# Three batches of attention interleaved with the MLP, and MLP weights split once and streamed from DRAM

## The chip, the cores and the metric

The kernel runs on one core of a Trainium2 chip. The core has TensorE (PE in the profile; PEld is its weight load), VectorE (DVE), ScalarE (ACT), GpSimd (POOL) and SyncE (SP), which here issues all DMAs. Each engine works its own list in order and waits on semaphores. The metric is the time of one execution on the device in microseconds (us).

## The reference

All data are float32. Three parts follow one another on 4 batches of 576 tokens (2304 in all), with 8 heads of 64.

```python
# 1. attention, block causal (blocks of 64)
scores = 0.125 * q @ k.T                      # per batch and head, 576 x 576
scores = where(block_i >= block_j, scores, -1e9)
attn = exp(scores - max(scores)); attn /= sum(attn) + 1e-9
x = (attn @ v)                                # to 2304 tokens x 512
# 2. MLP with a quadratic gate
h = x @ w_in                                  # 512 x 2048
g = where(h >= 1, h, where(h <= -1, 0, (h + 1)**2 / 4))
x = g @ w_out                                 # 2048 x 512
# 3. soft mixture: 8 experts, 4 slots each
logits = x @ phi                              # 2304 x 32
d = softmax(logits, over tokens); slots = d.T @ x
slot_out[e] = max(slots[e] @ w1[e], 0) @ w2[e]    # 512 x 1024, 1024 x 512
out = softmax(logits, over slots) @ slot_out      # 2304 x 512
```

## The kernel before, in words

**Splits.** Products of parts 1 and 2 run in the fp32r type of TensorE. To keep precision an operand is split into a high part (a copy to fp32r) and a low part (value minus high part), and hi*hi + hi*lo + lo*hi are added up.

**Attention (lines 402 to 476 and their like on the other engines).** 32 heads are taken in 16 pairs. A pair has 6 steps (`BINS`), 96 steps in all. A step's scores (lines 420, 422) go to PSUM; VectorE takes the maxima (865), ScalarE the exponentials with their sums (702), VectorE inverts the sums (873, 875), GpSimd normalises the probabilities (1115). TensorE transposes them 11 steps later (436, `T_LAG`), ScalarE copies the transposed blocks out of PSUM (714), and TensorE multiplies by V 17 steps later (456, `V_LAG`). VectorE copies the result to `x` (881 to 884). Three buffers hold probabilities. For each head SyncE loads q and k twice (296), VectorE scales and splits (849, 850, 855), GpSimd subtracts k (1109) and a DMA copies the high part of q (310).

**MLP (lines 479 to 518).** It begins after the last scores; the transposes and products of the last pairs are drained between its first steps (`drain_of`). There are 8 units of 288 tokens, each with 16 steps, one per chunk of 128 hidden features. `first(i)` makes h of a chunk: 4 blocks of the inner dimension, 3 matmuls each, 288 columns. Two PSUM banks (4, 5) take turns. ScalarE makes relu(h/2 + 1/2) (750), VectorE squares it with a clip at 1 (922) and takes the maximum with h in PSUM (927), ScalarE makes the high part (757), VectorE the low part (931). `second(i)`, two steps later (`LAG`), multiplies by the second weights, feature-major: 4 blocks of the output, 3 matmuls each, 288 columns, into banks 0 to 3. All 16 chunks of weights are loaded (326), split by ScalarE (744) and VectorE (892, 911), and stay in SBUF for all units.

**Beside the MLP**, in steps 2 to 9 of the next unit, TensorE does the logits of the unit (529, 537), transposes y to token-major form (553), transposes the weights of the dispatch (560) and adds to the slots (568).

**End.** After the last unit come its own logits and slots, layer 1 of the experts (581), layer 2 (611), the combination (690) and the stores (396). Expert weights are 32 MiB: ten tiles of 2 MiB (353) go where the MLP's weights and x were, two of them from the end of the last unit but one, the others as pairs of chunks are used for the last time; layer 2's other six tiles come in quarters (363), each after a part of layer 1 has freed its place.

SyncE issues its DMAs in one order written in the code, and a wait in that list holds all DMAs behind it.

```python
T_LAG = 2 * NB - 1                       # 11 steps from scores to transposes
V_LAG = T_LAG + NB                       # 17 steps to the product with V
LAG = 2
for step in range(STEPS): attention_step(step)          # lines 627, 628 on TensorE
for i in range(MLP_STEPS + LAG):                        # line 629
    if i < MLP_STEPS: first(i)
    if before is not None: attention_step(before)       # drain of the last pairs
    if i >= LAG: second(i - LAG)
```

Of the kernel before, what the change touches and what calls it, by code (L numbers as in the profile page):

```python
# [11 lines left out]
P = 128  # L12
# [10 lines left out]
def build(nc, qk, v_main, v_tail, w_mlp, phi, w1, w2, out):  # L23
# [11 lines left out]
    U = S // 2  # L35
    UNITS = TOKENS // U
    TT = U // 3
    NT = 3 * UNITS
# [3 lines left out]
    EFC = EF // P  # L42
    pe, act, dve, pool, sp = nc.tensor, nc.scalar, nc.vector, nc.gpsimd, nc.sync

    with ExitStack() as ctx:
# [18 lines left out]
        l_tok = place("l_tok", [TT, NT, SLOTS])  # L64
        d_tok = place("d_tok", [TT, 3, SLOTS])
        slot_acc = place("slot_acc", [TT, DM])
        part = place("part", [P, U])
        exp_all = place("exp_all", [P, U])
        small = place("small", [P, 64])
        XH_AT = at[0]  # L70
        x_hi = place("x_hi", [P, 2, DC, U], F32R)
# [6 lines left out]
        YT_AT = at[0]  # L78
        y_t = place("y_t", [P, DC, U])
        masks = place("masks", [P, two_s + 64], F32, YT_AT)  # L80
        YTOK_AT = at[0]
        y_tok = place("y_tok", [TT, 3, DM])
        at[0] += 512
        X_AT = at[0]
        x = place("x", [P, UNITS, DC, U])
        x_lo = place("x_lo", [P, UNITS, DC, U], F32R, X_AT)
        W_AT = at[0]
        W_STEP = 8192
        w_raw, w_lo, w_hi = [], [], []
        for f in range(FF):  # L90
            w_raw.append(place(f"w_raw{f}", [P, 2, DM], F32, W_AT + f * W_STEP))
            w_lo.append(place(f"w_lo{f}", [P, 2, DM], F32R, W_AT + f * W_STEP))
            w_hi.append(place(f"w_hi{f}", [P, 2, DM], F32R, W_AT + f * W_STEP + W_STEP // 2))
        assert W_AT + FF * W_STEP <= SBUF_TOP


        EARLY = 3
        N_PROB, N_QK = 3, 4
# [3 lines left out]
        HEAD_W = 1280  # L102
        P_OFF = [0, 128, 384, 768]
        at[0] = XH_AT
        qk_raw = [place(f"qk_raw{i}", [P, QK_W]) for i in range(2)]
        assert at[0] <= G_AT + 512
        at[0] = YT_AT + 4 * QK_W
        v_sb = [place(f"v_sb{i}", [P, KB, 2, D]) for i in range(2)]
        stats = place("stats", [P, 2, 9])
        rsum = place("rsum", [P, N_PROB, 9])  # L110
        inv = place("inv", [P, N_PROB, 9])
        assert at[0] <= X_AT
        at[0] = W_AT + EARLY * W_STEP
        qk_1 = [place(f"qk_1{i}", [P, QK_W], F32R) for i in range(N_QK)]
        qk_2 = [place(f"qk_2{i}", [P, QK_W], F32R) for i in range(N_QK)]
        prob = [None] * N_PROB
        for p in range(pairs - N_PROB, pairs):
            prob[p % N_PROB] = place(f"prob{p % N_PROB}", [P, 2 * HEAD_W + S])
        prob_t = [place(f"prob_t{i}", [P, 2 * HEAD_W + KB * P]) for i in range(2)]
        assert at[0] <= W_AT + FF * W_STEP  # L120


        tile_at = [X_AT - 512, X_AT - 512 + 16384] + [W_AT + 2 * k * W_STEP for k in range(8)]
# [9 lines left out]

        W2_EARLY = {}
        for k, (e, q) in enumerate([(2, 0), (3, 0), (2, 1)]):
            offset = (XH_AT, XH_AT + 4096, tile_at[1] + 16384)[k]
            W2_EARLY[e, q] = place(f"w2_early{k}", [P, 2, DM], F32, offset)
        h_sb = [place(f"h_sb{g}", [P, EF], F32, G_AT + 4096 * g) for g in range(2)]
        y2_sb = [place(f"y2_sb{g}", [P, DM], F32, YT_AT + 2048 * g) for g in range(2)]
        so_r = place("so_r", [P, DM], F32R, YTOK_AT)  # L140
        slot_in = place("slot_in", [TT, DM], F32, YTOK_AT + 2048)
        st_sb = place("st_sb", [P, DC, SLOTS], F32, YTOK_AT + 4096)
        rs = place("rs", [TT, 2, NT], F32, YTOK_AT + 4608)
        c_at = tile_at[6]
        c4 = place("c4", [TT, NT, 4, SLOTS], F32, c_at)
# [9 lines left out]
        T4_LOW = BANK - 2 * P  # L155
        T4_AT = 3 * BANK - T4_LOW
        BINS = [[(0, 3, 0)], [(1, 3, BANK)], [(0, 1, 2 * BANK), (None, 4, T4_AT)],
                [(0, 2, 0), (0, 0, 384)], [(1, 2, BANK), (1, 0, BANK + 384)], [(1, 1, 2 * BANK)]]
        NB = len(BINS)
        NSTAT = sum(len(items) for items in BINS)  # L160
        STAT = {item[:2]: n for n, item in enumerate(item for items in BINS for item in items)}
        keys_of = lambda t: P * (t + 1) if t < 4 else S
        prob_at = lambda hd, t: 2 * HEAD_W if t == 4 else HEAD_W * hd + P_OFF[t]
        BLOCKS = [(hd, t, kb) for hd in range(2) for kb in range(4) for t in range(kb, 4)]
        T_COL = {(hd, kb): P * BLOCKS.index((hd, kb, kb)) for hd in range(2) for kb in range(4)}
        BLOCKS += [(None, 4, kb) for kb in range(KB)]
        N_FILL = -(-len(BLOCKS) // 4)
        Q_CUT = 2 * P
        RANGES = [(0, Q_CUT, 7, 0), (Q_CUT, T4, 7, 0), (T4, S, 7, T4 - Q_CUT)]
        PV = [[(0, 0)], [(0, 1)], [(1, 0)], [(1, 1), (1, 2)], [(1, 3), (2, 0), (2, 1)], [(2, 2), (2, 3), (2, 4)]]  # L170
        NORMALISE_AT = {0: [(0, 3), (0, 2), (0, 0), (0, 1)], 3: [(1, 3), (1, 2), (1, 0), (1, 1), (None, 4)]}


        T_LAG = 2 * NB - 1
        V_LAG = T_LAG + NB
        STEPS = NB * pairs
        DRAIN_TO = STEPS + V_LAG + 2
        PHI_FROM = 30
        W_EVERY, W_LOAD_AT, W_SPLIT_AT = 30, 5, 17
        LAG = 2  # L180
        AHEAD = 5
        MLP_STEPS = UNITS * FF

        def drain_of(i):

            if i == 0:
                return None, None
# [1021 lines left out]
```

## Time and profile before

| | |
|---|---|
| time, 3 runs | 728.6 us median (727.87, 728.6, 730.4) |
| profiled execution | 729.39 us, span 728.2 us |
| TensorE busy | 681.6 us (94%), 5134 matmuls |
| VectorE, ScalarE, GpSimd busy | 416.5 (57%), 316.6 (43%), 155.7 (21%) |
| DMA | 77.48 MB, mean 106 GB/s |
| mean granted TensorE clock | 0.97 |

The span runs from the first to the last instruction; the time of the execution has 1.2 us more around it. A matmul's busy time holds its whole way through the array, so that neighbours overlap; what a matmul costs in a stream is the distance from its start to the next one's.

### The profile page before, as it was taken

The numbers are of one execution on the slowest core, as the hardware profiler recorded it, in microseconds if no ns is written. First come the engines' busy times: TensorE is split into PE (matmuls) and PEld (weight loads), VectorE is DVE, ScalarE is ACT, GpSimd is POOL, SyncE is SP. The second block draws the span as 40 slices with busy tenths as digits, with TensorE's granted clock in tenths as the row PEclk, the third lists the DMA queues.
The fourth block names the chain that finished last, engine by engine and source line by source line (L and its number), as shares of the span: only waits on it lengthen the run. The fifth ranks groups of instructions, "written<-read, shape, count | busy, mean of one in ns | idle before, by whom it ended". The sixth has DMA issues, their size and how long they took to land.

```text
span 728.2 us, 13436 instructions
## 1 busy us (share of the span) xinstructions
PE 681.6 (94%) x5134; PEld 582.8 (80%) x5134; DVE 416.5 (57%) x862; ACT 316.6 (43%) x762; POOL 155.7 (21%) x221
## 2 busy tenths in 40 slices
PE   3599999999989999999999999999999999997976
PEld 2476776676778999999999999999999999993322
DVE  5888989989555664445445455445445445444314
ACT  4567767777654443333323333333333333322102
POOL 4688878768470000000000000000000000000000
PEclk9699999999999999999999999999999999997995
DMA  7748766785242200000000000000000017787966
GB/s 182 198 110 199 186 162 162 182 189 127 74 165 85 105 1 2 1 1 1 1 1 1 1 1 1 1 1 2 1 1 1 1 40 302 275 314 313 326 281 259
DMA packets 21696, 77.48 MB, mean 106 GB/s; under 512 B 3712, under 2 KB 4736, under 8 KB 20352
## 3 DMA queue, kind: packets, MB, share of 16 engines
q1 hardware_dynamic: 21632, 76.62, 34.1%
q8 instruction: 41, 0.67, 0.4%
q14 instruction: 23, 0.19, 0.1%
HBM read 66.65 MB, written 4.72 MB: 98 GB/s over the span
## 4 chain that ended last, share of the span: by engine, by line
PE 79%; DMA 8%; DVE 6%; issue 2%; ACT 2%; SPq 2%; DVEq 0%; ACTq 0%
PE banks L493 10%; PE banks L512 9%; PE banks L495 9%; PE banks L494 9%; PE banks L514 9%; PE banks L513 9%; PE banks L456 5%; PE banks L420 4%; DMA qk<-qk 4%; PE banks L436 4%; PE banks L422 3%; PE banks L581 2%; DMA w_sb<-w 2%; DVE stats L865 2%; DMA qk_raw<-qk 1%
## 5 line engine op out<-in xcount | busy, mean ns | idle before, releaser
L493 PE MATMUL banks<-x_hi,w_hi 128*128 128x288 f32 x512 | 155.2, 303 | 0.5 <-DVE w_lo L892 0.4
L512 PE MATMUL banks<-g_hi,w_hi 128*128 128x288 f32 x512 | 152.4, 298 | 0.0
L514 PE MATMUL banks<-g_hi,w_lo 128*128 128x288 f32 x512 | 151.2, 295 | 0.0
L494 PE MATMUL banks<-x_lo,w_hi 128*128 128x288 f32 x512 | 151.1, 295 | 0.0
L495 PE MATMUL banks<-x_hi,w_lo 128*128 128x288 f32 x512 | 150.8, 295 | 0.0
L513 PE MATMUL banks<-g_lo,w_hi 128*128 128x288 f32 x512 | 150.5, 294 | 0.0
L922 DVE SCALAR_TENSOR_TENSOR g_a<-g_a 128x288 f32<-128x288 f32 x128 | 58.7, 459 | 145.3 <-ACT g_a L750 144.8
L750 ACT ACTIVATE g_a<-banks,small 128x288 f32<-128x288 f32 x128 | 64.0, 500 | 144.1 <-PE banks L495 144.1
L757 ACT ACTIVATE g_hi<-g_full 128x288 fp32r<-128x288 f32 x128 | 56.8, 444 | 121.9 <-DVE g_full L927 121.9
L493 PEld LDWEIGHTS banks<-x_hi,w_hi 128*128 128x128 f32 x512 | 96.1, 188 | 13.0 <-issue 11.6
L1115 POOL TENSOR_SCALAR prob<-prob,inv 128x512 f32<-128x512 f32 (+2 forms) x144 | 98.5, 701 | 34.7 <-DVE inv L875 32.3
L931 DVE TENSOR_TENSOR g_lo<-g_full,g_hi 128x288 fp32r<-128x288 f32 x128 | 59.0, 461 | 70.2 <-ACT g_hi L757 70.2
L512 PEld LDWEIGHTS banks<-g_hi,w_hi 128*128 128x128 f32 x512 | 96.4, 188 | 1.6 <-issue 1.5
L513 PEld LDWEIGHTS banks<-g_lo,w_hi 128*128 128x128 f32 x512 | 96.3, 188 | 0.0
L495 PEld LDWEIGHTS banks<-x_hi,w_lo 128*128 128x128 f32 x512 | 96.2, 188 | 0.0
L494 PEld LDWEIGHTS banks<-x_lo,w_hi 128*128 128x128 f32 x512 | 96.2, 188 | 0.0
L514 PEld LDWEIGHTS banks<-g_hi,w_lo 128*128 128x128 f32 x512 | 96.1, 188 | 0.0
L702 ACT ACTIVATE prob<-banks,stats 128x512 f32<-128x512 f32 (+2 forms) x144 | 78.3, 548 | 38.5 <-DVE stats L865 37.4
L420 PE MATMUL banks<-qk 128*128 128x512 f32 (+2 forms) x192 | 70.4, 377 | 24.0 <-DMA qk<-qk 13.9
L420 PEld LDWEIGHTS banks<-qk 128*128 128x128 f32 x192 | 39.3, 205 | 46.7 <-DMA qk<-qk 22.6
L865 DVE TENSOR_REDUCE stats<-banks 128x1 f32<-128x512 f32 (+2 forms) x144 | 68.7, 514 | 8.2 <-PE banks L422 6.5
L714 ACT ACTIVATE prob_t<-banks 128x512 f32<-128x512 f32 (+1 forms) x112 | 59.7, 548 | 31.0 <-PE banks L436 30.7
(112 smaller groups left out, 831.9 us busy)
## 6 DMA issues: line engine op xcount, KB each, us to landing
w_sb<-w SPq DMA_DIRECT2D x10, 2048.0 KB, 8.4
qk_raw<-qk SPq DMA_DIRECT2D x64, 304.0 KB, 4.6
w_sb<-w SPq DMA_DIRECT2D x21, 512.0 KB, 10.4
w_raw<-w_mlp SPq DMA_DIRECT2D x16, 512.0 KB, 5.2
qk<-qk SPq DMA_DIRECT2D x32, 160.0 KB, 4.2
out<-o_sb SPq DMA_DIRECT2D x18, 256.0 KB, 3.1
v_sb<-v_main SPq DMA_DIRECT2D x16, 256.0 KB, 4.6
w_early<-w SPq DMA_DIRECT2D x3, 512.0 KB, 12.7
```

The source lines that it names most:

```text
L420: pe.matmul(flat[:, c + k0:c + k1], one[:, P * t:P * t + P], one[:, K_AT + k0:K_AT + k1], start=(h == of[0]), stop=False)
L493: pe.matmul(o, wh, xh, start=(c == 0), stop=False)
L494: pe.matmul(o, wh, xl, start=False, stop=False)
L495: mm = pe.matmul(o, wl, xh, start=False, stop=(c == DC - 1))
L512: pe.matmul(o, wh, gh, start=(f == 0), stop=False)
L513: pe.matmul(o, wh, gl, start=False, stop=False)
L514: mm = pe.matmul(o, wl, gh, start=False, stop=(f == FF - 1))
L702: act.activation(prob[b][:, o:o + keys_of(t)], flat[:, at_:at_ + keys_of(t)], ACT.Exp, bias=stats[:, p % 2, c:c + 1], scale=1.0, accum_out ...
L714: act.activation(prob_t[p % 2][0:rows, BANK * i:BANK * i + width], bank[0:rows, b, 0:width], ACT.Copy).then_inc(s_pt, 1)
L750: act.activation(g_a[:, i % 2, :], bank[:, 4 + i % 2, 0:U], ACT.Relu, bias=half, scale=0.5).then_inc(s_ga, 1)
L865: dve.tensor_reduce(stats[:, p % 2, c:c + 1], flat[:, at_:at_ + keys_of(t)], AX.X, ALU.max, negate=True).then_inc(s_max, 1)
L1115: pool.tensor_scalar(v, v, inv[:, b, c:c + 1], 1.0, ALU.mult, ALU.mult).then_inc(s_norm, 1)
```

## The change

The units, the order, the weights and the second product change together.

- **Ticks.** All engines walk one list of ticks. A pair has three phases instead of six steps: query tiles 0 and 2 of both heads, tile 1 with the joint tail tile, tile 3. The 12 phases of the first batch take one tick each (ticks 0 to 11). The MLP starts at tick 14: `first(i)` is in tick 14 + 2i, `second(i)` in tick 19 + 2i. The phases of batch 2 are in ticks 12 to 38 (7 ticks per pair), those of batches 3 and 4 in ticks 72 to 133 (8 per pair). Transposes come 2 or 3 ticks after the scores (`TU`), the product with V 1 or 2 ticks after those (`PV`). Two buffers hold probabilities instead of three.
- **Banks.** h has one bank (7), y three (4 to 6), scores two (0, 1; before the MLP also 6, 7). Everything else takes turns in banks 2 and 3 (2 to 5 before the MLP).
- **MLP.** 6 units of 384 tokens, 96 steps. `first` has 384 columns. `second` is token-major: the gate's output is the stationary operand, the weights move, 512 columns, 3 blocks of tokens, 3 matmuls each. y comes out token-major and is transposed to feature-major for the logits.
- **Gate.** ScalarE makes w = relu(h/4 + 1/4), which frees the bank; VectorE makes min(w, 1/2)*w and max(w - 1/4, that), both from SBUF; the factor 4 is in the split.
- **x** is kept as high and low parts in a ring of 1152 tokens. ScalarE copies the high part out of PSUM, VectorE subtracts.
- **Weights.** Chunks 0, 4, 8, 12 stay in SBUF. The other 12 pass through four slots. In unit 0 a chunk is loaded raw, split by ScalarE and GpSimd (VectorE before), and SyncE writes both parts to a scratch tensor in DRAM; later units load both parts from there.
- **Expert weights.** Tiles 0 to 3 are loaded from tick 146 on, 4 and 5 during the last unit, 8 at its last first product, 6, 7 and 9 after it. Two early quarters instead of three.

```diff
+        N_RING = 4
+        HOME = list(range(0, FF, 4))
+        STREAM = [f for f in range(FF) if f not in HOME]
+        slot_of = lambda f: HOME.index(f) if f in HOME else len(HOME) + STREAM.index(f) % N_RING
+        w_scr = nc.dram_tensor("w_scr", (FF, 2, P, 2 * DM), F32, kind="Internal").ap()
...
+        PRO_PHASES = 12
+        M0 = PRO_PHASES + 2
+        first_tick = lambda i: M0 + 2 * i
+        second_tick = lambda i: M0 + 2 * (i + LAG) + 1
+            if a < PRO_PHASES:
+                SC.append(a)
+            elif a < 2 * PRO_PHASES:
+                SC.append(PRO_PHASES + round((a - PRO_PHASES) * 7 / 3))
+            else:
+                SC.append(M0 + 58 + (a - 2 * PRO_PHASES) * 8 // 3)
+            TU.append(SC[a] + (2 if a < PRO_PHASES else 3))
+            PV.append(TU[a] + (1 if a < PRO_PHASES else 2))
+        split_w_at = {M0 + 2 * f - 5: f for f in range(FF)}
...
+            def load_raw(f):                                   # SyncE
+                s = slot_of(f)
+                if f not in HOME and STREAM.index(f) >= N_RING:
+                    n = STREAM.index(f)
+                    sp.wait_ge(s_y, Y_USED(STREAM[n - N_RING]))
+                    sp.wait_ge(s_keep[n % N_RING], 32 * (n // N_RING))
+                sp.dma_start(raw_slot[s][:].rearrange("p a n -> p (a n)"), w_mlp[f]).then_inc(s_w[s], 16)
+            def keep_split(f):
+                sp.wait_ge(s_wlo, f + 1)
+                for half, src in enumerate((lo_slot, hi_slot)):
+                    src = src[slot_of(f)][:].rearrange("p a n -> p (a n)").bitcast(F32)
+                    sp.dma_start(w_scr[f, half], src).then_inc(s_keep[slot_of(f) - len(HOME)], 16)
...
+                    if n >= N_RING:
+                        loads_at[second_tick(FF * u + STREAM[n - N_RING])] = (u, f)
+                    elif u:
+                        loads_at[second_tick(FF * (u - 1) + STREAM[n - N_RING])] = (u, f)
+            keep_at = {t + 1: f for t, f in split_w_at.items() if f in STREAM}
+            first_raw = [0, 1, 2, 3, 4, 5, 8, 12]
...
+                for j in range(NJ):                            # TensorE, second(i)
+                    o = bank[:, 4 + j, :]
+                    gh, gl = g_hi[:, i % 3, P * j:P * j + P], g_lo[:, i % 3, P * j:P * j + P]
+                    pe.matmul(o, gh, wh, start=(f == 0), stop=False)
+                    pe.matmul(o, gh, wl, start=False, stop=False)
+                    mm = pe.matmul(o, gl, wh, start=False, stop=(f == FF - 1))
...
+            for t in range(TICKS):                             # TensorE
+                if t >= M0:
+                    i, odd = divmod(t - M0, 2)
+                    if not odd and i < MLP_STEPS:
+                        first(i)                               # waits s_ga >= i (the gate of i - 1 has read bank 7)
+                    if odd and i >= LAG:
+                        second(i - LAG)
+                if t < M0 and t in scores_at:
+                    scores(scores_at[t])
+                for a, i in fills_at.get(t, []):
+                    transposes(a, i)
+                if t >= M0 and t in scores_at:
+                    scores(scores_at[t])
+                if t in pv_at:
+                    times_v(pv_at[t])
...
+            for t in range(TICKS):                             # ScalarE
+                if t >= M0:
+                    i, odd = divmod(t - M0, 2)
+                    if i < MLP_STEPS and not odd:
+                        gate(i)
+                    if i < MLP_STEPS and odd:
+                        split_g(i)
+                for a, i in fills_at.get(t, []):
+                    copy_fill(a, i)
+                if t >= M0 and t in scores_at:
+                    exps(scores_at[t])
+                if t in pv_at:
+                    copy_x(pv_at[t])
+                if t in split_w_at:
+                    split_w(split_w_at[t])
...
-                dve.scalar_tensor_tensor(out=a, in0=a, scalar=1.0, in1=a, op0=ALU.min,
-                                         op1=ALU.mult).then_inc(s_gv, 1)
-                dve.tensor_tensor(g, bank[:, 4 + i % 2, 0:U], a, ALU.max).then_inc(s_gv, 1)
+                dve.scalar_tensor_tensor(out=g, in0=w, scalar=0.5, in1=w, op0=ALU.min,
+                                         op1=ALU.mult).then_inc(s_gv, 1)
+                dve.scalar_tensor_tensor(out=g, in0=w, scalar=0.25, in1=g, op0=ALU.subtract,
+                                         op1=ALU.max).then_inc(s_gv, 1)
...
+            def split_w_lo(f):                                 # GpSimd
+                s = slot_of(f)
+                pool.wait_ge(s_whi, f + 1)
+                pool.tensor_tensor(lo_slot[s][:], raw_slot[s][:], hi_slot[s][:].bitcast(F32),
+                                   ALU.subtract).then_inc(s_wlo, 1)
...
+        TILE_ORDER = [0, 1, 2, 3, 4, 5, 8, 6, 7, 9]
+            expert_at = {PV[PHASES - 1] + 8 + 8 * n: n for n in range(4)}
```

## Rows read from the trace of the kernel before

**Rows 1.** Busy us (instructions) by stage; granted clock, DMA share, GB/s
```profile
core 0: us, PE busy (x) PEld busy (x) DVE busy (x) ACT busy (x) POOL busy (x), PEclk, DMA share, GB/s
...
9.20:56.07 46.87, 34.44 (x191) 27.22 (x191) 38.61 (x70) 25.44 (x79) 31.14 (x33) 0.82 0.68 168
56.07:198.00 141.93, 136.15 (x1134) 99.90 (x1131) 122.12 (x244) 104.84 (x309) 106.50 (x135) 1.00 0.65 157
198.00:270.40 72.40, 69.56 (x557) 61.72 (x556) 41.96 (x75) 35.03 (x62) 13.28 (x45) 1.00 0.27 99
270.40:657.50 387.10, 387.10 (x2906) 372.48 (x2904) 184.80 (x417) 133.15 (x286) 0.00 (x0) 1.00 0.12 46
657.50:728.20 70.70, 54.38 (x358) 21.46 (x357) 24.52 (x43) 12.60 (x24) 0.00 (x0) 0.81 0.76 296
```

**Rows 2.** Chain of waits, shares of the span by engine
```profile
PE 79%; DMA 8%; DVE 6%; issue 2%; ACT 2%; SPq 2%; DVEq 0%; ACTq 0%
```

**Rows 3.** TensorE in order of time, one MLP step: start, us, line
```profile
340.01 0.29 PE L493 MATMUL banks<-x_hi,w_hi 128*128 128x288 f32 x1
...
341.61 0.30 PE L512 MATMUL banks<-g_hi,w_hi 128*128 128x288 f32 x1
```

**Rows 4.** Chain in order of time, MLP: the same place of two units
```profile
332.06 0.62 PE banks L529 x8
...
387.37 0.62 PE banks L529 x8
```

**Rows 5.** TensorE in order of time, one pair of heads
```profile
150.54 0.50 PE L420 MATMUL banks<-qk 128*128 128x512 f32 x1
150.88 0.39 PE L422 MATMUL banks<-qk 128*128 128x512 f32 x1
151.11 0.60 PE L436 MATMUL banks<-ident,prob 128*128 128x128 f32 x4
...
157.00 0.34 PE L422 MATMUL banks<-qk 128*128 128x384 f32 x1
157.18 0.22 PE L420 MATMUL banks<-qk 128*128 128x128 f32 x1
...
161.66 0.50 PE L420 MATMUL banks<-qk 128*128 128x512 f32 x1
```

**Rows 6.** TensorE in order of time: first scores of pairs 1 and 5
```profile
9.21 0.80 PE L420 MATMUL banks<-qk 128*128 128x512 f32 x1 [9.21 <-DMA qk<-qk]
...
56.07 0.50 PE L420 MATMUL banks<-qk 128*128 128x512 f32 x1
```

**Rows 7.** Busy time by stretch at the end, columns as in Rows 1
```profile
668.00:674.00 6.00, 5.62 (x29) 2.18 (x33) 3.79 (x7) 0.84 (x1) 0.00 (x0) 0.50 0.38 153
...
680.00:700.00 20.00, 19.68 (x182) 8.18 (x178) 6.83 (x10) 3.42 (x6) 0.00 (x0) 1.00 0.98 389
```

**Rows 8.** Line 326, the raw weight loads of 512 KB
```profile
DMA to landing us min/median/max: 3.5/5.2/8.7
```

**Rows 9.** DMA issues: count, KB each, median us to landing
```profile
w_sb<-w SPq DMA_DIRECT2D x10, 2048.0 KB, 8.4
```

**Rows 10.** Groups by form: busy us, mean ns of one, idle before
```profile
L1109 POOL TENSOR_TENSOR qk<-qk_raw,qk 64x576 fp32r<-64x576 f32 x32 | 47.0, 1469 | 23.4 <-DVE qk L850 21.5
...
L702 ACT ACTIVATE prob<-banks,stats 128x384 f32<-128x384 f32 x32 | 18.6, 581 | 17.9 <-DVE stats L865 17.9
...
L865 DVE TENSOR_REDUCE stats<-banks 128x1 f32<-128x384 f32 x32 | 17.7, 552 | 1.1 <-PE banks L422 0.7
...
L744 ACT ACTIVATE w_hi<-w_raw 128x1024 fp32r<-128x1024 f32 x13 | 13.5, 1047 | 0.0
```

**Rows 11.** Line 855, the subtraction of q: duration ns min/median/max
```profile
L855 DVE SCALAR_TENSOR_TENSOR qk<-qk_raw,qk x32: 821/1268/1528, 6.9 to 181.0; 64x640 fp32r<-64x640 f32 x32
```

**Rows 12.** Chain in order of time, the end
```profile
669.50 16.23 PE banks L581 x128
...
706.88 2.42 PE banks L611 x16
```

More of the change, by code:

```diff
@@ new lines, in build @@
+        fill_tick = lambda a, i: TU[a] + (1 if i == 2 and a >= PRO_PHASES else 0)
+        scores_at = {SC[a]: a for a in range(PHASES)}
+        inverse_at = {SC[a] + 1: a for a in range(PHASES)}
+        pv_at = {PV[a]: a for a in range(PHASES)}
+        fills_at = {}
+        for a in range(PHASES):
+            for i in range(len(FILLS_OF[a % 3])):
+                fills_at.setdefault(fill_tick(a, i), []).append((a, i))
+        split_at, split_q_at = {}, {}
+        for h in range(2, heads):
+            t = SC[3 * (h // 2 - 1) + h % 2]
+            split_at[t] = h
+            split_q_at[t + 1] = h
@@ L199, in build, with score_col @@
+        for j in range(NJ):
+            hold_next(("turn_y", last, j), (0, 1, 2, 3))
+        for name in ("part", "sum", "turn_d", "slots"):
+            hold_next((name, last), (0, 1, 2, 3))
+        def score_col(a, g, c):
+            return BANK * bank_of["scores", a, g] + c - GROUPS[a % 3][g][0][2]
         s_masks, s_zero, s_band, s_diag = sem("s_masks"), sem("s_zero"), sem("s_band"), sem("s_diag")
@@ L430, in transposes @@
+            def transposes(a, i):
+                blocks, b = FILLS_OF[a % 3][i], bank_of["fill", a, i]
+                pe.wait_ge(s_norm, max(NORMED[a, hd, t] for hd, t, _ in blocks))
+                if a == 0 and i == 0:
                     pe.wait_ge(s_diag, DIAG_IDENT)
-                if fill_before[p, i] is not None:
-                    pe.wait_ge(s_pt, COPIED(*fill_before[p, i]))
+                for key in before["fill", a, i]:
+                    pe.wait_ge(*drained(key))
                 for k, (hd, t, kb) in enumerate(blocks):
@@ new lines, in times_v @@
+                pe.wait_ge(s_pt, max(COPIED[a, i] for i in range(len(FILLS_OF[r]))))
+                for key in before["pv", a]:
+                    pe.wait_ge(*drained(key))
+                steps = len(PV_OF[r][0])
+                for n in range(steps):
+                    for hd in range(2):
+                        blk, off, w, c, kb = PV_OF[r][hd][n]
+                        src = P * blk + off
+                        mm = pe.matmul(bank[64 * hd:64 * hd + 64, b, c:c + w], v_sb[p % 2][:, kb, hd, :],
+                                       prob_t[a % 2][:, src:src + w], start=(kb == 0),
+                                       stop=(n == steps - 1), skip_group_check=True)
@@ L653, in pe_program @@
+            for j in range(NJ):
+                side_turn_y(last, j)
             side_partial(last)
[L654 to L655 removed]
             side_logits(last)
[L657 removed]
             side_turn_d(last)
@@ L713, in copy_fill @@
+            def copy_fill(a, i):
+                blocks, b = FILLS_OF[a % 3][i], bank_of["fill", a, i]
+                rows, w = (P if blocks[0][2] < 4 else 64), P * len(blocks)
+                act.wait_ge(s_turn, TURNED[a, i])
+                if a >= 2 and i == 0:
+                    act.wait_ge(s_pv, PV_DONE(a - 2))
+                if a < 2 and i == 0:
                     act.wait_ge(s_zero, ZERO_ALL)
-                act.activation(prob_t[p % 2][0:rows, BANK * i:BANK * i + width], bank[0:rows, b, 0:width],
+                act.activation(prob_t[a % 2][0:rows, BANK * i:BANK * i + w], bank[0:rows, b, 0:w],
@@ L820, in act_program @@
+            for j in range(NJ):
+                side_turn_y(last, j)
             side_logits(last)
-            side_turn_y(last, 2)
             act.wait_ge(s_row, 2)
```

1030 lines of the change are left out of this document (484 added, 546 removed).

## The prediction

> **What bounds the kernel now.** I read the busy time by stage first, then TensorE's own rows in the two long stages, then the chain of waits at both ends. [Rows 1] cut the span of 728.2 us at five points that the code sets: the first scores at 9.2, the scores of the fifth head pair at 56.07, the first product of the MLP at 198, its second unit, its last product at 657.5. The reader is to see that TensorE is busy for 387.10 of 387.10 us in the MLP, 136.15 of 141.93 in the attention, and only 34.44 of 46.87 in the first four pairs, and that VectorE is near its limit in the attention (122.12 of 141.93). The chain [rows 2] says the same: TensorE holds 79% of it, and the rest is DMA and VectorE, at the start and the end.
>
> So the kernel is a sum of TensorE's stretches. In the MLP two 288-wide matmuls start 133.3 ns apart (twelve from 340.01 to 341.61, [rows 3]), so a step of 24 takes 3.20 us. A unit repeats after 55.31 us [rows 4]: 16 steps are 51.2, and 4.1 go to the work beside it (logits, transposes, slots). In the attention one pair of heads follows another after 11.12 us (150.54 to 161.66) where TensorE issues without a gap [rows 5]. Wherever the period is longer, something else was late.
>
> **The change part by part.** *MLP.* 128 steps of 24 matmuls become 96 steps of 12 with 384 columns and 9 with 512. The columns are the same (884,736); only the cost per instruction falls. A 512-wide score matmul is followed after 0.23 us and a 384-wide one after 0.18 [rows 5], that is 13 ns over the 213 and 160 that the columns take at one per 2.4 GHz cycle, as with 288 (133.3 against 120). I take 173.3 and 226.7 ns: 12 x 173.3 + 9 x 226.7 = 4.12 us per step, 395.5 us in 96, against 409.6: 14 us less. Taken as read, 0.18 and 0.23 give 406, the upper end; the columns alone would be 369, the lower. The Trainium skill (TensorE: Matmul & The Clock Gate, section on the back-to-back issue gap) gives only about 2.5 ns over the columns per matmul; by that figure 1,056 fewer instructions would save 3 us and not 14. The trace has 13 ns at every width it shows, so the sum stays with the rows.
>
> *Work beside the MLP.* Six units instead of eight, each with 12 transposes as before, and logits a third wider: 4.1 grows to about 4.4 us (5.5 if all of it grew by a third). Five lie inside the MLP, 22 us against 7 x 4.1 = 29.
>
> *Attention.* Blocks, scores and products are the same in number of columns; 28 products with V per pair instead of 22 bring at most six starts, each of two passes, at the 13 ns above: 0.2 us, 2 us in all, the upper end. I keep 11.1 us per pair. Twelve pairs now run inside the MLP's ticks: 133 us of TensorE, no longer bound by VectorE, which in 3.5 steps and a pair has 122.12 / 12.8 = 9.5 us [rows 1], 3.5 x 3 x 0.55 = 5.8 and 1.5 for the inversions, 17 in 25.5.
>
> *Start.* The first four pairs run in 12 ticks with transposes two and products three ticks behind their scores, so all 44 us of four pairs are done by tick 14; before, TensorE was busy 34 us up to 56.07 at a granted clock of 0.82. The fifth pair started at 56.07 after 9.21 [rows 6]; this was set by DMA and VectorE. Now eight raw weight loads of 512 KB go through the same queue in ticks 0 to 7 (DMA was at 0.68 there, [rows 1]; at the 389 GB/s of [rows 7] 1.35 us each, 11 us), VectorE gets three inversions per pair and the subtraction of x, and GpSimd begins to split weights at tick 9. I take 12.5 to 13 us per pair, tick 12 at 61 and the first MLP product at 68 us (62 with the old pace, 78 if each load delays its pair in full).
>
> *Weights.* They no longer fit. Four of 16 chunks stay; twelve pass through four slots. In units 1 to 5 a chunk comes back as two loads of 512 KB when its slot's last product is done, and is needed four ticks, 8.2 us, later. A 512 KB load landed after 5.2 us in the median [rows 8], a 2 MB one after 8.4 [rows 9]; two of 512 KB lie between, about 6 us. The cover is 2 us; I price this at nothing, and at 60 times the excess where it is gone.
>
> Unit 0 is different. From chunk 6 on the raw load waits for the slot, in the same tick in which ScalarE's queue holds the chunk's split. Each ring turn is: load 5.2, with the write-back of the chunk before it in the same queue (up to 2.7 us per MB) say 5.8; ScalarE's split 1.05 [rows 10]; the subtraction, which moves from VectorE to GpSimd, 1024 elements at the 1469 ns per 576 of [rows 10], 2.6; then SyncE, which waits for that subtraction to issue the write-back (two issues, 0.9) before it reaches the next raw load; semaphores 0.7. Together 11.1 us per chunk. Between chunk 6 and chunk 15 that is 7 turns and 6.6 us until the last split: 84 us. TensorE's own work from the second product of step 1 to the first product of step 14 is ten steps (41.2) and 2.8 pairs (31.4), 72.6 us. And behind the waiting split stand ScalarE's gate of the next step and the copies of transposed probabilities: the product with V in the tick after (ticks 22, 24, 33, 36, 38) waits for such a copy. Followed tick by tick this puts step 14 at 91: a stall of 18 us (0 if loads land in 3.5 us and queue behind nothing; 46 at 8.7 us, the slowest of [rows 8], and one wait of GpSimd per turn).
>
> *Other waits.* Only banks 2 and 3 are left for fills, products and one score group. Where two fills follow the scores of query tile 1 they wait for its exponentials (2.5 us after the scores: 0.55 maximum, 0.58 exponential per 384 columns, [rows 10]): 4 us in ticks 14 to 21, 0.6 us per pair in batches 3 and 4 (5). For queues that wait on each other, 4 more. The single bank for the first product costs nothing: its relu needs 0.6 us, and the second product of another step, 2.04 us, lies between. Sum of the stalls 31 us (10 to 65).
>
> Against this stands how GpSimd shares memory with VectorE. The same subtraction of q took 821 ns at its shortest and 1268 in the median [rows 11], so a neighbour costs it 0.4 us. The Trainium skill (SBUF — State Buffer, section on the two separate sides) says that a GpSimd instruction and a VectorE one with two SBUF inputs take a port pair in turn, each for its whole length. All three VectorE instructions of the new gate have two SBUF inputs, and in unit 0 GpSimd has 2.6 us pieces. By that rule the median above is explained, and the ring's turn grows; this is the third case below.
>
> *End.* Before, from the last product at 657.50 to the end 70.7 us, bound by DMA: layer 1 at 669.50, the last weights at 706.88 [rows 12], that is 49.4 us in which some 16 MB came (296 GB/s over the stage, [rows 1], less 4.7 MB of output). Now seven tiles (14.7 MB) are there at the MLP's end; 18.9 MB are left, at 389 GB/s [rows 7] 48.5 us, and 2 to land. The queue has work until layer 1 frees slots, so the dip between 668 and 674 (153 GB/s, [rows 7]) goes. The chain beside it gets 3 us longer but stays under the DMA. I take 72 (69 to 77).
>
> **The sum.** 68 + 395.5 + 133 + 22 + 31 = 649.5 for the last product (657.5 before), + 72 = 721.5 of span. The profiled execution took 729.39, 1.2 over its span, and the median is 728.6, 0.8 below that execution: 722.7, or 722 on the scale of the median.
>
> **Rivals.** (1) *As summed*, 722: 38 us go (MLP 14, beside it 7, waits in the attention 17), 31 come back as stalls inside the MLP, 18 of them in unit 0, and 1 at the end. Chance 0.45, own range 710 to 735.
>
> (2) *The ring is hidden.* Loads land near 3.5 us, and TensorE always has a fill or score ahead: stalls 10, time 701. For it: the attention loses only 5.8 us in 141.93 today [rows 1]. Against it: there the lag is 11 and 17 steps, here 3 and 5 ticks. Chance 0.20.
>
> (3) *The ring sets unit 0, slower than before.* Load, ScalarE, GpSimd, SyncE are one loop with no slack. It decides from 12 us per turn: the 6 us between 722 and 728 are spread over 7 turns. At 14.7 (load 8.7, ScalarE 1.05, GpSimd 2.6 and a wait behind one 1.47 us piece, SyncE 0.9) the loop takes 113 us instead of 84, the time is 722 + 28 = 750; at 13, 736. I price the case at 745. For it: GpSimd was 75% busy in the attention [rows 1] and gets the splits on top; against it, waiting engines leave GpSimd free just then. Chance 0.27.
>
> (4) *The stream is late* in units 1 to 5: if two loads need 8.7 us instead of 6, 60 chunks x 0.5 = 30 us, 753. The loads of [rows 8, 9] speak against it. Chance 0.08.
>
> **How the numbers follow.** A difference under 0.3% (2.2 us) is no change that a measurement of this kernel can tell. Case 1 is split 0.7 faster, 0.2 same, 0.1 slower; with case 2 faster is 0.51, same 0.09, slower 0.40. The range is 700 to 752: it takes in case 2's centre and most of case 3.
>
> **What would show it.** Two first-product matmuls 173 ns apart and a full step of 4.12 us in a stretch without attention; the first MLP matmul near 68 us; in unit 0 ScalarE's split waiting for the raw load's DMA in six ticks and TensorE idle about 18 us up to step 14; almost no idle TensorE after it; the last product near 650 us and 72 us behind it. The prediction is wrong in its first step if TensorE's spacing is above 13 ns over the columns, in its main one if chunks 6 to 15 come faster than 9 or slower than 12 us apart, and in its bound if TensorE waits for stream loads in units 1 to 5.

## The result, and the profile after

The changed kernel takes 776.0 us (median of 4 runs, 773.99 to 776.54) against 728.5 us before on the same chip (4 runs): ratio 1.064, 95% interval 1.0615 to 1.067. It is slower, and outside the range of 700 to 752. The forecast was 722.

By stage, in the windows view (columns as in [rows 1]): from the first scores to the first MLP product, to the logits of the first unit, to those of the last unit, to the end.

```profile
core 0: us, PE busy (x) PEld busy (x) DVE busy (x) ACT busy (x) POOL busy (x), PEclk, DMA share, GB/s
9.13:92.70 83.57, 56.41 (x412) 46.11 (x412) 47.01 (x111) 40.41 (x127) 41.67 (x49) 0.80 0.60 159
92.70:274.00 181.30, 140.07 (x867) 120.79 (x871) 95.99 (x156) 72.79 (x170) 76.27 (x94) 0.89 0.51 167
274.00:704.00 430.00, 423.67 (x2589) 365.49 (x2588) 235.00 (x469) 172.55 (x422) 75.96 (x86) 1.00 0.57 195
704.00:772.80 68.80, 51.44 (x339) 18.92 (x339) 22.93 (x42) 10.87 (x21) 0.00 (x0) 0.86 0.87 351
```

The last two rows are as forecast: TensorE is busy for 424 of 430 us at clock 1.00, and the end takes 69. The loss is in the first two, where no engine is near its limit and TensorE idles 27 and 41 us. Its clock is below 1.00 there, and the busy time itself is longer by that. The chain of waits says the same; against [rows 2] TensorE has gone from 79% to 57%:

```profile
PE 57%; DVE 13%; DMA 7%; issue 4%; ACT 4%; SPq 2%; POOL 2%; ACTq 0%; DVEq 0%; POOLq 0%
```

In the undisturbed part, TensorE in order of time (as [rows 3]): one MLP step starts at 626.16, the next at 630.35. Inside it the products of 384 columns come 0.17 to 0.18 us apart and those of 512 columns 0.23.

```profile
626.16 0.33 PE L593 MATMUL banks<-x_hi,w_hi 128*128 128x384 f32 x1
...
628.27 0.39 PE L613 MATMUL banks<-w_hi,g_hi 128*128 128x512 f32 x1
...
630.35 0.33 PE L593 MATMUL banks<-x_hi,w_hi 128*128 128x384 f32 x1
```

ScalarE in order of time, in the first unit. Line 840 is the split of a raw weight chunk, 846 the gate, 853 the gate's high part, 817 the copy of transposed probabilities; in brackets is what the engine waited for.

```profile
132.83 1.06 ACT L840 ACTIVATE w_hi<-w_raw 128x1024 fp32r<-128x1024 f32 x1 [5.93 <-DMA w_raw<-w_mlp]
133.79 0.56 ACT L846 ACTIVATE g_a<-banks,small 128x384 f32<-128x384 f32 x1
...
137.35 0.52 ACT L853 ACTIVATE g_hi<-g_full 128x384 fp32r<-128x384 f32 x1
147.12 1.06 ACT L840 ACTIVATE w_hi<-w_raw 128x1024 fp32r<-128x1024 f32 x1 [9.25 <-DMA w_raw<-w_mlp]
148.09 0.56 ACT L846 ACTIVATE g_a<-banks,small 128x384 f32<-128x384 f32 x1
148.55 1.07 ACT L817 ACTIVATE prob_t<-banks 128x512 f32<-128x512 f32 x2
```

SyncE's issue of the load for which the second of these splits stands (chunk 7), and of the next load (chunk 9):

```profile
140.98 0.82 SPq L406 DMA_DIRECT2D w_raw<-w_mlp  x1
...
155.43 0.33 SPq L406 DMA_DIRECT2D w_raw<-w_mlp  x1
```

And TensorE's product with V (line 570), which needs the copies of line 817:

```profile
134.98 1.98 PE L570 MATMUL banks<-prob_t,v_sb 128*64 128x128 f32 x16 [7.31 <-ACT prob_t L817]
...
149.28 1.98 PE L570 MATMUL banks<-prob_t,v_sb 128*64 128x256 f32 x12 [5.41 <-ACT prob_t L817]
```

The reader is to see the order: ScalarE arrives at the split at 137.9, the load is issued only at 140.98 (a second product ended at about 139.97 and freed its slot), and the gate and the copies behind the split run from 148.09 on. TensorE stands until they have run. Over the whole stage the view of line 840 sums ScalarE's waits, and the view of waits TensorE's (us, times, longest):

```profile
L840 ACT ACTIVATE w_hi<-w_raw x16: 1047/1060/1092, 71.3 to 235.0; 128x1024 fp32r<-128x1024 f32 x16
its engine sat idle before it (us, times) until:
  DMA w_raw<-w_mlp: 37.9, 6
```
```profile
PE banks L570 <- ACT prob_t L817: 27.9, 6, 7.5
```

The start: VectorE in order of time, with x's low part (975, 978), the next head's q and k split (937) and the maxima (955).

```profile
52.55 0.43 DVE L975 TENSOR_TENSOR x_lo<-banks,x_hi 128x256 fp32r<-128x256 f32 x1 [4.18 <-ACT x_hi L829]
52.89 0.48 DVE L937 TENSOR_SCALAR qk<-qk_raw 128x640 fp32r<-128x640 f32 x1
...
57.80 0.29 DVE L978 TENSOR_TENSOR x_lo<-banks,x_hi 128x128 fp32r<-128x128 f32 x1 [2.33 <-ACT x_hi L833]
...
59.11 0.49 DVE L937 TENSOR_SCALAR qk<-qk_raw 128x640 fp32r<-128x640 f32 x1
```

Both splits of q and k stand behind a wait for ScalarE's copy of x. TensorE then waits for the copy of that head's q, which is issued after the split: its scores came at 64.72, with 4.62 us of idle time in front.

### The profile page after: what moved, and what is told of

It is laid out like the page before. It is cut to its first block, busy times and chain, and to the rows that moved or that the text cites. A ratio compares the mean times of both kernels' runs of the same rounds, so it can differ in the third digit from the quotient of the medians.

```text
span 772.8 us, 11689 instructions
## 1 busy us (share of the span) xinstructions
PE 671.6 (87%) x4202; PEld 551.3 (71%) x4202; DVE 405.5 (52%) x791; ACT 302.1 (39%) x741; POOL 198.6 (26%) x237
## 4 chain that ended last, share of the span: by engine, by line
PE 57%; DVE 13%; DMA 7%; issue 4%; ACT 4%; SPq 2%; POOL 2%; ACTq 0%; DVEq 0%; POOLq 0%
PE banks L593 7%; PE banks L613 7%; PE banks L595 7%; PE banks L594 7%; PE banks L615 7%; PE banks L614 7%; DMA w_raw<-w_mlp 4%; PE banks L570 4%; DVE g_full L991 3%; PE banks L552 3%; DVE stats L955 3%; PE banks L684 2%; DVE inv L963 2%; DMA w_sb<-w 2%; ACT prob L805 2%
## 5 line engine op out<-in xcount | busy, mean ns | idle before, releaser
L991 DVE SCALAR_TENSOR_TENSOR g_full<-g_a 128x384 f32<-128x384 f32 x96 | 77.0, 802 | 156.8 <-ACT g_a L846 155.9
L593 PE MATMUL banks<-x_hi,w_hi 128*128 128x384 f32 x384 | 135.9, 354 | 1.0 <-issue 1.0
L595 PE MATMUL banks<-x_hi,w_lo 128*128 128x384 f32 x384 | 130.1, 339 | 0.0
L594 PE MATMUL banks<-x_lo,w_hi 128*128 128x384 f32 x384 | 129.6, 338 | 0.0
L1190 POOL TENSOR_SCALAR prob<-prob,inv 128x384 f32<-128x384 f32 (+2 forms) x144 | 100.2, 712 | 113.2 <-DVE inv L965 113.2
L613 PE MATMUL banks<-w_hi,g_hi 128*128 128x512 f32 x288 | 119.6, 415 | 0.0
L614 PE MATMUL banks<-w_lo,g_hi 128*128 128x512 f32 x288 | 115.4, 401 | 0.0
L615 PE MATMUL banks<-w_hi,g_lo 128*128 128x512 f32 x288 | 115.4, 401 | 0.0
L805 ACT ACTIVATE prob<-banks,stats 128x384 f32<-128x384 f32 (+2 forms) x144 | 77.7, 549 | 77.1 <-DVE stats L955 54.1
L955 DVE TENSOR_REDUCE stats<-banks 128x1 f32<-128x384 f32 (+2 forms) x144 | 66.3, 512 | 65.2 <-PE banks L524 64.8
L570 PE MATMUL banks<-prob_t,v_sb 128*64 128x128 f32 (+2 forms) x896 | 62.2, 288 | 32.1 <-ACT prob_t L817 27.9
L595 PEld LDWEIGHTS banks<-x_hi,w_lo 128*128 128x128 f32 x384 | 72.6, 189 | 0.0
```

The source lines that it names most:

```text
L570: mm = pe.matmul(bank[64 * hd:64 * hd + 64, b, c:c + w], v_sb[p % 2][:, kb, hd, :], prob_t[a % 2][:, src:src + w], start=(kb == 0), stop=( ...
L593: pe.matmul(o, wh, xh, start=(c == 0), stop=False)
L594: pe.matmul(o, wh, xl, start=False, stop=False)
L595: mm = pe.matmul(o, wl, xh, start=False, stop=(c == DC - 1))
L613: pe.matmul(o, gh, wh, start=(f == 0), stop=False)
L614: pe.matmul(o, gh, wl, start=False, stop=False)
```

## The experiments

Theories: **A**, the start is a loop through VectorE's order (split of q and k behind x's low part, behind ScalarE's copy, behind its exponentials). **B**, GpSimd's weight pieces hold up VectorE's gate. **C**, ScalarE stands at a raw load issued in its own tick. **Ring**, the third case of the forecast: the parts of a ring turn are too long in themselves. **D**, the raw loads of the first ticks slow those of q and k. Times are medians; ratios are to the kernel before on the same chip, and differences in us between kernels are differences of ratios times 728.5. "First" is the start of the first MLP product, "logits" that of the first unit's logits (line 641), both from the profile; that is one execution, in c1 5 us and in c7 4 us above the median, in c8 2 us below it. "Split later" counts from the changed kernel. In the expectations the first, second and third run are e1, e2 (on VectorE) and e3, the sixth is c2, the tenth c3, and c7's base is c5. Their 161 us for unit 0 end at a point before the logits that is not on record; only the differences can be compared with the last column.

| kernel | us | ratio, 95% interval | first | logits | between |
|---|---|---|---|---|---|
| changed | 776.0 | 1.064 (1.0615 to 1.067) | 92.7 | 274.0 | 181.3 |
| e1 q, k split ahead of x | 760.8 | 1.047 (1.0436 to 1.0497) | 81.0 | 256.7 | 175.7 |
| e2 low halves on VectorE | 768.1 | 1.057 (1.0547 to 1.0593) | 93.1 | 268.1 | 175.0 |
| e2 low halves in eight | 775.2 | 1.067 (1.0602 to 1.0737) | 94.9 | 275.8 | 180.9 |
| e3 weight split 2 ticks later | 740.7 | 1.021 (1.0177 to 1.0234) | 92.1 | 239.5 | 147.4 |
| e6 weight split 1 tick later | 739.1 | 1.018 (1.0152 to 1.0198) | 93.2 | 235.5 | 142.3 |
| e5 copies to DRAM 4 ticks later | 775.7 | 1.068 (1.065 to 1.0711) | 93.9 | 275.1 | 181.2 |
| e4 first raw loads later | 771.7 | 1.063 (1.06 to 1.0661) | 90.2 | 269.9 | 179.7 |
| c1 = e1 + e3 | 721.6 | 0.995 (0.9925 to 0.998) | 79.1 | 224.7 | 145.6 |
| c2 = c1 + e2 on VectorE | 718.0 | 0.988 (0.9848 to 0.9916) | 80.4 | 218.6 | 138.2 |
| c3 = c2 + x split next tick | 716.0 | 0.985 (0.9825 to 0.9871) | 80.1 | 216.0 | 135.9 |
| c4 = c2, split 3 ticks later | 723.3 | 0.995 (0.9934 to 0.9972) | 79.4 | 221.9 | 142.5 |
| c5 = c3, split 1 tick later | 721.3 | 0.990 (0.9866 to 0.9942) | 79.5 | 218.7 | 139.2 |
| c6 = c5 + first raw loads later | 721.2 | 0.990 (0.9838 to 0.9958) | 77.4 | 217.9 | 140.5 |
| c7 = c5, little normalising | 719.8 | 0.989 (0.9833 to 0.9945) | 83.9 | 220.0 | 136.1 |
| c8 = c3 + first raw loads later | 712.7 | 0.980 (0.9777 to 0.9827) | 73.6 | 208.4 | 134.8 |

**The order on VectorE (e1).**

```diff
                 if t in inverse_at:
                     inverses(inverse_at[t])
-                if t in pv_at:
-                    split_x(pv_at[t])
                 if t in split_q_at:
                     split_q(split_q_at[t])
                 if t in split_at:
                     split(split_at[t])
+                if t in pv_at:
+                    split_x(pv_at[t])
```

> One edit: in VectorE's list of a tick the next pair's q and k are split before the low part of x is taken, instead of behind it. If the late start (first MLP product at 92.7 us instead of 68) is a loop through VectorE's order (split behind the x split, which waits for ScalarE's copy, which stands behind the exponentials): first product at 68 to 78, time 752 to 762, unit 0 as long as it was (161 us). If the eight raw weight loads beside the attention's loads set the start: first product stays at 88 to 93, time 772 to 777.

The first product comes 11.7 us earlier, the time falls by 13. A is shown, for about half of the 25 us by which the first product was late (81.0 where 68 to 78 was expected).

**GpSimd beside the gate (e2, two ways).**

```diff
-                pool.tensor_tensor(lo_slot[s][:], raw_slot[s][:], hi_slot[s][:].bitcast(F32),
+                dve.tensor_tensor(lo_slot[s][:], raw_slot[s][:], hi_slot[s][:].bitcast(F32),
                                    ALU.subtract).then_inc(s_wlo, 1)      # at the end of the same tick
```

> One edit: the low halves of the MLP weights (16 pieces of 128x1024, 2.37 us each on GpSimd) are taken by VectorE at the end of the same tick. If GpSimd's pieces hold VectorE's gate up (gate 4.07 us at worst, 0.56 median, 2 to 4 us each time on the chain): no gate over 1 us, unit 0 from 161 to 140-148, time 755 to 763. If the ring alone sets unit 0: it gains 6 turns x 1.3 us, time 766 to 770. If VectorE's own list is what is full in unit 0, it gets 16 x 1.1 us more: no gain or slower, 776 to 790.

```diff
+                for n in range(8):
+                    k = (slice(None), n // 4, slice(P * (n % 4), P * (n % 4) + P))
+                    mm = pool.tensor_tensor(lo_slot[s][k], raw_slot[s][k], hi_slot[s][k].bitcast(F32), ALU.subtract)
+                mm.then_inc(s_wlo, 1)
```

> The changed kernel with one edit: GpSimd takes each low half in eight instructions of 128x128 instead of one of 128x1024. If a VectorE instruction with two inputs in SBUF stands until the GpSimd instruction under way is done, the gate's worst falls from 4.06 us to under 1.5 and the time by 3 to 8 us (768 to 773). If the gate is slow for another reason (both engines taking turns at a finer grain): worst stays at 3 to 4 us, time 774 to 782 by the extra issues.

In the changed kernel one gate on VectorE (line 991, 0.56 us in the median) and GpSimd's two instructions beside it read:

```profile
118.21 4.05 DVE L991 SCALAR_TENSOR_TENSOR g_full<-g_a 128x384 f32<-128x384 f32 x1 [0.23 <-ACT g_a L846]
```
```profile
118.06 1.43 POOL L1181 TENSOR_TENSOR qk<-qk_raw,qk 64x576 fp32r<-64x576 f32 x1 [2.69 <-DVE qk L938]
119.46 2.39 POOL L1195 TENSOR_TENSOR w_lo<-w_raw,w_hi 128x1024 fp32r<-128x1024 f32 x1
```

The gate ends at 122.26, 0.41 us after both GpSimd instructions. Eleven gates of the unit take more than 1 us at line 991 (1.83 to 4.05). With the pieces on VectorE (1.2 to 1.6 us each) the worst is 1.79, and the time falls by 5; 768.1 lies in the range given to a shorter ring turn (766 to 770) and not in the gate's (755 to 763). In eight pieces only two are over 1 us, so the length of GpSimd's instruction sets most of these waits. But one of the two takes 3.60: it stood beside the 1.43 us instruction and six pieces that followed each other without a gap. The eight pieces take some 4.0 us where one took 2.39, and the time does not fall (775.2 where 768 to 773 was expected). B is a real wait. Moving the pieces to VectorE is worth about 5 us in both pairs that differ by it (changed and e2, c1 and c2); what the gate's wait alone is worth is not shown.

**ScalarE at the load (e3, e6), and SyncE's copies (e5).**

```diff
-        split_w_at = {M0 + 2 * f - 5: f for f in range(FF)}
+        split_w_at = {M0 + 2 * f - 3: f for f in range(FF)}      # e3; - 4 in e6
-            keep_at = {t + 1: f for t, f in split_w_at.items() if f in STREAM}
+            keep_at = {t + 5: f for t, f in split_w_at.items() if f in STREAM}      # e5 alone
```

> One edit: in unit 0 the split of a weight chunk (ScalarE's high half, GpSimd's low half, SyncE's copy to DRAM) stands two ticks later in all three lists, 3 ticks ahead of its first product instead of 5. If the loss is that ScalarE stands at a load issued in its own tick (37.9 us of waits, 6 times) and holds gate and exponentials behind it: unit 0 from 161 to 135-148, time 750 to 763. If the turn of the ring itself sets unit 0 (11.1 us for 8.2 us of room), the wait only moves to TensorE: 770 to 785.

> The changed kernel with the weight split of unit 0 one tick later (4 ticks ahead of its first product; 5 in the changed kernel, 3 in the third run). If ScalarE stands at a load that is issued in its own tick, a tick (2 to 6 us in this stage) of distance takes most of it: six waits of 6.3 us on average lose 2 to 4 us each, time 750 to 764. If the gain of the third run came from less GpSimd work beside the gate at the same time, one tick shifts that as well as two: 740 to 746.

> The changed kernel with one edit: only SyncE's copies of a split chunk to DRAM stand 4 ticks later in its list; the splits of ScalarE and GpSimd stay. If the loads were late because SyncE stood at these copies: unit 0 shorter by 10 to 30 us, time 746 to 766. If it is ScalarE that stands at the load, wherever the copies are: 772 to 778.

The first edit moves ScalarE's split, GpSimd's subtraction and SyncE's copy together, since all three lists follow `split_w_at`. This is the largest cause. One tick gives 34 us, two give 32, and both times lie below their expected ranges (from 750 up). The time of e6 is in fact nearer the range of its rival, less GpSimd work beside the gate (740 to 746); the traces decide. In e3 GpSimd still holds the gate up (ten times over 1 us at line 991, 4.05 at worst), ScalarE waits for no load, and the stage is 33.9 us shorter. In e6 the hold-up falls on the gate's last subtraction instead (line 1000, ten times 2.3 to 4.1 us). And e2 and c2, both without GpSimd's pieces, differ by the edits of e1 and e3: 50 us, of which e1 alone gave 13.

In e6 ScalarE in order of time, at the place of the 9.25 us wait:

```profile
140.37 1.06 ACT L840 ACTIVATE w_hi<-w_raw 128x1024 fp32r<-128x1024 f32 x1 [0.85 <-DMA w_raw<-w_mlp]
```

and the stage from its first product to the first unit's logits, with TensorE's waits for the copies in it:

```profile
core 0: us, PE busy (x) PEld busy (x) DVE busy (x) ACT busy (x) POOL busy (x), PEclk, DMA share, GB/s
93.20:235.50 142.30, 130.24 (x863) 113.49 (x863) 99.87 (x156) 73.42 (x170) 79.61 (x94) 0.98 0.64 212
```
```profile
PE banks L570 <- ACT prob_t L817: 1.9, 3, 1.2
```

ScalarE has five waits of 0.8 to 1.8 us left of six with 37.9 in all, and TensorE's waits for the copies fall from 27.9 to 1.9. TensorE's busy time for the same work falls from 140.07 to 130.24, and the clock is 0.98 instead of 0.89. The splits and subtractions of the ring turn take as long as before, and its eight loads land after 4.6 us on average instead of 5.3, some 6 us in all; so the Ring theory falls as the main cause. e5 changes nothing: that SyncE stands at the copies was not what made the loads late.

**The raw loads of the first ticks (e4).**

```diff
-            first_raw = [0, 1, 2, 3, 4, 5, 8, 12]
+            first_raw = {M0 + 2 * f - 9: f for f in (0, 1, 2, 3, 4, 5, 8, 12)}
```

> One edit: the eight raw weight loads that stand in ticks 0 to 7 stand 4 ticks ahead of their split, so none is issued in ticks 0 to 4. If they slow the loads of q, k and v in the start: first product 8 to 20 us earlier than 92.7, time 756 to 768. If the start is a loop through VectorE's order: first product at 90 to 95, time 772 to 780.

The first product comes 2.5 us earlier and the ratio is the same within its interval: D is not the cause as long as A holds.

**Together (c1, c2, c4).**

> The edits of the first and third run together: VectorE splits q and k ahead of the low part of x, and the weight split of unit 0 stands two ticks later. If the start's loop and ScalarE's stand at the loads are two separate losses, their gains add: 776 - 15 - 35 = 726 (722 to 731), first product near 81, 147 us from there to the first unit's logits. If both runs took away the same wait in part: 733 to 741.

> As the run before it, and the low halves of the weights on VectorE. If GpSimd's pieces are a third separate loss (the second run gained 8 us): 715 to 722. If that gain came from the shorter turn of the ring, which the later split has hidden: 724 to 730. If VectorE's list is full once the other waits are gone: 730 to 745.

> The version of the sixth run with the weight split 2 ticks ahead of its first product instead of 3. If loads are still late for ScalarE there (the turn is 11.1 us for 8.2 of room): 712 to 717. If the split is then itself late for TensorE (ScalarE 1.06 + VectorE 1.2 us behind a full tick): 720 to 735.

The gains of e1 and e3 add, and a little more (50 us against 13 + 32). c1 is 0.5% faster than the kernel before. Its 721.6 look like the forecast's 722, but by its ratio it is at 725, and its first product comes at 79 and not at 68: that the totals are close is luck. With the low halves on VectorE the time falls by 5 us more. In c4 TensorE's weight loads wait for the low half instead (8.4 us at line 593, ten times): two ticks ahead is too late, five was too early.

**What is left of the start (c3, c5, c6, c7, c8).** In c3 x's low part moves into the next tick, between the two groups of maxima:

```diff
                 for g in range(2):
+                    if g and between is not None:
+                        split_x(between)
                     dve.wait_ge(s_scores, SCORED(a, g))
```

> The version of the sixth run (718.0), and in the start the low part of x is taken in the next tick, between VectorE's two groups of maxima. If the start is still a loop of maxima, exponentials, copies, x split and the next maxima (4.7 us a phase where TensorE's own work is some 3.3), a phase loses 0.8 us or more: first product at 69 to 74 instead of 80.4, time 706 to 713. If GpSimd's normalising (2.2 to 2.9 us a phase, behind VectorE's inverses) sets the phase: first product at 78 to 82, 716 to 720.

> The version of the tenth run (716.0) with the weight split 4 ticks ahead of its first product instead of 3, which alone took 739.1 against 740.7. If unit 0 is now bounded by TensorE and the attention's own chain: the same, 713 to 718. If a tick of distance to the load is too little once VectorE takes the low halves: 718 to 726.

> As the run before it, and the first eight raw weight loads stand 5 ticks ahead of their split, so that none is issued in ticks 0 to 4. If these loads slow the second and third pair's q and k: second pair's scores at 23 to 25 us instead of 27.1, first product at 74 to 78 instead of 80.1, time 709 to 714. If not: within 2 us of the run before it.

> As the base run of this call, with the softmax normalisation left out but for 32 columns of a tile (GpSimd's 2.2 to 2.9 us a phase become under 1). If TensorE's wait for GpSimd sets the start's phase: first product at 68 to 74, time 702 to 710. If the phase is set by maxima, exponentials and copies: first product at 77 to 81, time 712 to 717.

> The version of the tenth run (716.0) and the first eight raw weight loads 4 ticks ahead of their old place of the split, so none in ticks 0 to 4. If they slow the start as in the pair of runs before (first product 77.4 instead of 79.5) and nothing gives it back: first product at 77 to 78, time 712 to 715. If unit 0 gives it back as there: 715 to 719.

c3 gains 2.5 us, no more than the two intervals leave open, and the first product stays at 80.1: the loop that it was to break is not what sets the start. c5 is 4 us slower than c3, as its second case expected; why is not shown. c7 speaks against GpSimd: with hardly any normalising the first product comes later (83.9), and none of four executions is under 715.8 where 702 to 710 was expected. In c6 the second pair's scores come at 24.00 instead of 26.64, as expected, and the first product 2.1 us earlier; the time stays. In c8, with the split three ticks ahead of its product, the first product comes at 73.6 and the time falls to 712.7. D is thus worth 2.1 and 6.5 us of the start once A is gone, and 0.4 and 3.4 us of the time. c8 by stage:

```profile
core 0: us, PE busy (x) PEld busy (x) DVE busy (x) ACT busy (x) POOL busy (x), PEclk, DMA share, GB/s
9.13:73.60 64.47, 48.42 (x413) 39.11 (x413) 47.92 (x112) 39.85 (x126) 43.86 (x49) 0.97 0.71 185
73.60:208.40 134.80, 128.28 (x867) 113.03 (x870) 90.10 (x170) 73.48 (x171) 48.98 (x78) 0.99 0.70 234
208.40:639.40 431.00, 425.04 (x2589) 366.96 (x2588) 233.16 (x469) 172.67 (x422) 73.36 (x86) 1.00 0.56 195
```

The first two stages are 19.1 and 46.5 us shorter than in the changed kernel, the third is the same. c8 beats both kernels: 2.0% (1.7 to 2.2) faster than the one before.

## Why the prediction was wrong, step by step

**The MLP's step: nearly right.** 4.19 us (626.16 to 630.35) for 4.12. The first products are 0.176 us apart and the second ones 0.231, that is 16 and 18 ns over the columns, so by its own sign (13 ns) this step was wrong, by 7 us in 96 steps. That the trace before has 13 ns at every width was a misreading: it has them at 288 columns, and 0.18 and 0.23 us [rows 5] are 20 and 17. The unit without attention repeats after 71.6 us (logits at 576.98 and 648.56); forecast 70.3.

**Attention inside the MLP, and the stream: right.** A unit with four pairs takes 115.6 us (365.32 to 480.93), 44 more than one without: 11.0 per pair, as taken. No wait for a streamed load is among the waits of units 1 to 5; the loads land after 3.3 and 4.4 us in the median:

```profile
w_lo<-w_scr SPq DMA_DIRECT2D x60, 512.0 KB, 3.3
w_hi<-w_scr SPq DMA_DIRECT2D x60, 512.0 KB, 4.4
```

From the first unit's logits to the last's the forecast's terms give 431 us (75 first and 78 second products, 315; eight pairs, 89; side work of five units, 22; stalls, 5); it took 430. As the steps were some 5 us longer than forecast there, the other terms were about as much too large, and that the sums agree is in part luck. The end: 72 forecast, about 70 measured from the last product.

**The stalls of unit 0: the wait was named, its loop and its price were wrong.** From the first product to the unit's logits the forecast's terms give about 150 us (21 first and 18 second products, 80; four pairs, 44; stalls, 22; the rest transposes and queues); it took 181. The six ticks with ScalarE at the load are there as forecast, 37.9 us of waits, and so is TensorE waiting for the copies behind the split. The step that failed is "a stall of 18 us": these waits of TensorE are 27.9 us, and its busy time grew by some 10 us at the lower clock that came with the idling (below).

The 18 us came from a race: step 14 at 91 us by the ring, against 72.6 us of TensorE's own work laid beside it. The parts of the ring were sized about right (a load 5.4 us in the median, the split 1.06, the subtraction 2.39; for the 0.7 us of semaphores no row stands). But the loop is another one. From the issue of load 7 at 140.98 to that of load 9 at 155.43 there lie one behind the other the load (6.1 us), the split (1.06), the gate and the copies (1.1), the product with V (1.9) and the second product that frees the next slot (4.2): 14.45 us. GpSimd's subtraction and SyncE's copies lie beside this loop, and a part of TensorE's work lies in it. Beside the 9.25 us wait TensorE had 3.9 us of work left (139.97 to 143.87) and then stood for 5.41. The splits of chunks 6 and 15 were 102 us apart, 13.7 per turn by the forecast's own count instead of 11.1, and over the 12 that it had named as the sign of being wrong. With one tick of distance they are 71 us apart.

The third case of the forecast has about the right size for this stage (745 to 750, with 25 more from the start), and its condition came true, but not its cause: with the same split, subtraction and copies and loads hardly shorter, 34 us come back. The rule of the Trainium skill weighed there (SBUF — State Buffer, section on the two separate sides) is borne out as far as it goes: the gate of 4.05 us waited for two whole GpSimd instructions. Taking GpSimd's pieces away is worth some 5 us, not 28.

**The start: the step "first MLP product at 68 us" was wrong, 92.7.** The forecast took the old pace of 11.7 us per pair and added for DMA and VectorE's extra work. It did not read the new order of VectorE's list, where the split for the next pair stands behind a wait for ScalarE; a pair took 19 us (TensorE's waits for the second head's q ended at 26.68, 45.84 and 64.72). The order is 12 of the 25 us (e1). Of the rest, raw loads are 2 to 6 us (c6, c8) and c8 stands at 73.6, inside the forecast's bounds of 62 to 78. What the last 6 us are is not shown; in c6 a pair takes 13.0 us (38.84 to 51.84), of which TensorE is busy for 11.2.

**The clock: not in the forecast for unit 0.** TensorE idled 41 us there, and the granted clock was 0.89 over the stage, 0.74 between 120 and 140 us. After TensorE had stood for 7.31 us up to 134.98, the second product behind it began at 0.43 us per 512 columns, which is the lower of the two levels (1.2 GHz), and went on at 0.23, the upper:

```profile
137.48 0.63 PE L614 MATMUL banks<-w_lo,g_hi 128*128 128x512 f32 x1
137.91 0.63 PE L615 MATMUL banks<-w_hi,g_lo 128*128 128x512 f32 x1
138.34 0.47 PE L613 MATMUL banks<-w_hi,g_hi 128*128 128x512 f32 x1
...
138.88 0.39 PE L615 MATMUL banks<-w_hi,g_lo 128*128 128x512 f32 x1
139.11 0.40 PE L613 MATMUL banks<-w_hi,g_hi 128*128 128x512 f32 x1
```

A stall here cost its own length and some of what followed it: of the 39 us by which e6's stage is shorter, 26 are TensorE's waits for the copies and 10 its busy time (140.07 to 130.24).

## What to carry to other kernels

Where a wait is put into an engine's list, follow each thing behind it to the event that ends the wait: if the two meet, what stands behind the wait is part of the loop and cannot be counted as work beside it (here 27.9 of 37.9 us came through to TensorE). An instruction that uses a load belongs at least a tick behind the tick in which the load can be issued; here one tick was worth 34 of 776 us, and a tick too late cost 5 (c4 against c2). In a new list of one engine, look for work that feeds the next round (the split of the next pair) standing behind work that only finishes the last (the low part of x).

## What the runs showed of the hardware

GpSimd takes 2.39 us for a subtraction of 128x1024, but some 4.0 us for the same in eight instructions of 128x128, about 0.5 each. VectorE takes 1.2 us for it in the median. A gate on VectorE that met two GpSimd instructions back to back waited for both (4.05 us) and not only for the one under way; one of 3.60 us stood beside an instruction of 1.43 and six of the short pieces, another, beside the same kinds, took 1.71.
